# Attention's gate logits in the free columns of a score bank, computed ahead of a step's scores

**Trace summary.** How to read it: one execution, slowest core, us unless ns; L and a number is a source line. 1 busy time by engine, 2 the same in 40 slices (tenths; PEclk the granted TensorE clock), 3 DMA queues, 4 the chain that set the end, 5 groups by cost and what they waited for, 6 DMA issues and landing times. The chain is left out here.

```text
span 1035.9 us, 23988 instructions
## 1 busy us (share of the span) xinstructions
PE 960.2 (93%) x5870; PEld 775.9 (75%) x5871; DVE 485.5 (47%) x1714; ACT 483.8 (47%) x1164; POOL 233.7 (23%) x355
## 2 busy tenths in 40 slices
PE   5999999993899999999999999569999999999995
PEld 3777777772688788888888888458888888888884
DVE  4778778777356334562536632725111151111132
ACT  5878888883345234363535533415222252222251
POOL 2234334431112111111221311311111111121221
PEclk7999999997999999999999999889999999999998
DMA  5233332352663311542335510148111142111110
GB/s 179 77 123 117 124 116 100 123 195 94 228 223 123 110 42 46 180 160 77 113 126 197 192 35 32 46 141 317 42 42 50 41 163 79 41 41 41 41 42 1
DMA packets 45124, 110.36 MB, mean 107 GB/s; under 512 B 5932, under 2 KB 6812, under 8 KB 45088
## 3 DMA queue, kind: packets, MB, share of 16 engines
q1 hardware_dynamic: 36064, 86.91, 24.6%
q0 software_dynamic: 8880, 22.43, 5.9%
q10 hardware_dynamic: 144, 0.60, 0.2%
HBM read 86.32 MB, written 25.46 MB: 108 GB/s over the span
## 5 line engine op out<-in xcount | busy, mean ns | idle before, releaser
L990 PE MATMUL h_ps<-slots,xhi 128*128 (+1 forms) x440 | 180.8, 411 | 5.2 <-DVE xlo L1142 4.8
L990 PE MATMUL y_ps<-slots,hThi 128*128 x440 | 180.9, 411 | 3.9 <-DVE hTlo L1198 3.9
L992 PE MATMUL y_ps<-slots,hTlo 128*128 x440 | 174.0, 395 | 0.0
L991 PE MATMUL y_ps<-slots,hThi 128*128 x440 | 173.8, 395 | 0.0
L991 PE MATMUL h_ps<-slots,xhi 128*128 (+1 forms) x440 | 173.6, 395 | 0.0
L992 PE MATMUL h_ps<-slots,xlo 128*128 (+1 forms) x440 | 173.4, 394 | 0.0
L1198 DVE TENSOR_TENSOR hTlo<-hT_ps,hThi 128x512 fp32r<-128x512 f32 x110 | 70.9, 686 | 181.1 <-ACT hThi L1121 181.0
L1090 ACT ACTIVATE hid<-h_ps 128x512 f32<-128x512 f32 x110 | 65.9, 599 | 191.7 <-PE h_ps L992 191.7
L1142 DVE TENSOR_TENSOR xlo<-x_ps,xhi 128x512 fp32r<-128x512 f32 x57 | 39.4, 691 | 240.2 <-ACT xhi L1096 240.0
L1116 ACT ACTIVATE yrow<-y_ps,paybuf 128x512 f32<-128x512 f32 x55 | 37.9, 688 | 216.7 <-PE y_ps L992 216.7
L848 DVE TENSOR_TENSOR slots<-staging,slots 128x1024 f32 (+1 forms) x96 | 113.8, 1243 | 6.3 <-ACT slots L842 3.9
(11 more groups left out here) (186 smaller groups left out, 1495.4 us busy)
## 6 DMA issues: line engine op xcount, KB each, us to landing
staging<-in_w SPq DMA_DIRECT2D x48, 1024.0 KB, 5.7
xin<-bucket SPq DMA_DIRECT2D x57, 256.0 KB, 2.7
raw<-in_qk SPq DMA_DIRECT2D x24, 520.0 KB, 3.5
values<-in_v SPq DMA_DIRECT2D x24, 256.0 KB, 3.7
bucket<-zeros POOLq DMA_DIRECT2D x10, 264.0 KB, 2.3
bucket<-zeros SPq DMA_DIRECT2D x6, 264.0 KB, 2.9
paybuf<-bucket POOLq DMA_DIRECT2D x55, 8.0 KB, 2.1
consts<-in_consts ACTq DMA_DIRECT2D x1, 584.0 KB, 5.7
```

What stands on the lines that cost most here:

```text
L990: pe.matmul(out, lhs_hi[:, c, :], hi, start=(start and k == 0), stop=False, skip_group_check=True)
L991: pe.matmul(out, lhs_hi[:, c, :], lo, start=False, stop=False, skip_group_check=True)
L992: mm = pe.matmul(out, lhs_lo[:, c, :], hi, start=False, stop=(stop and k == len(chunks) - 1), skip_group_check=True)
```

**Timings so far.**

- time, median of 3 runs: 1041.56 us (1040.56 to 1042.9)
- the profiled execution: 1037.5 us, span 1035.9 us
- gates of attention (line L392), first and last start: 35.3 and 243.1 us
- TensorE busy, 150 to 200 us: 47.76 of 50 us
- VectorE and ScalarE busy, same stretch: 39.90 and 41.02 us
- granted TensorE clock, 60 to 200 us: 1.00
- TensorE waits of the gate for VectorE's sinkT: 7.6 us in all, 20 times, longest 1.1 us
- TensorE waits of the row transposes (L384) for ScalarE's oT: 4.9 us in all, 7 times, longest 1.1 us

**Reference program.**

```python
# attention, B=4 batches, H=8 heads, S=768 rows, head size 64
scores = scale * q @ k.T
keep = is_sink | in_window                    # first 4 keys, and the last 128 up to the row
a = softmax(where(keep, scores, -1e9))
x = (a @ v), heads side by side               # 3072 rows x 512
# two mixtures of 8 experts, one after the other; each row goes to its best expert
logits = x @ w_gate                           # the second adds a bias by modality
gate = softmax(logits)[best]
out = gate * (relu(x @ w1[best]) @ w2[best])
```

**Patch.** The logits move from `attn_misc` to columns of the second bank of score tile 0 that the scores leave free (`KEYS` and up). `gate` is emitted ahead of `scores` of its step and waits for the exponentials that have read the tile's last scores, no longer for the sink columns. The sink transpose no longer waits for the logits' copy; `scores` of a block's first step does.

```diff
-    sink_ps, logit_ps, ranks_ps = (m_ps[0:3 * H * NSINK, 0:P], m_ps[:, 256:256 + H * E],
+    sink_ps, logit_ps, ranks_ps = (m_ps[0:3 * H * NSINK, 0:P], s_ps[0][:, 1, KEYS:KEYS + H * E],
                                    s_ps[1][:, 0, KEYS:KEYS + E])
-    logits_wide = m_ps[:, 256:256 + GATE_COLS]
+    logits_wide = s_ps[0][:, 1, KEYS:KEYS + GATE_COLS]
...
         def scores(s, b):
...
+            if k == 0 and has(b, s - 12):
+                pe.wait_ge(logits_out, b * NBLK + (g - 2))
             if has(b, s - 2):
                 pe.wait_ge(probs_ready, b * STEPS + (s - 1))
...
         def turn(j, b):
...
                 if has(b, 4 * g - 1):
                     pe.wait_ge(sink_ready, b * NBLK + g)
-                if has(b, 4 * (g - 2)):
-                    pe.wait_ge(logits_out, b * NBLK + (g - 1))
                 pe.wait_ge(sink_gathered, b * NBLK + (g + 1))
...
         def gate(g, b):
             pe.wait_ge(oT_ready, b * NBLK + (g + 1))
-            if has(b, 4 * g + 7):
-                pe.wait_ge(sink_ready, b * NBLK + (g + 2))
+            pe.wait_ge(probs_ready, b * STEPS + (4 * g + 9) if has(b, 4 * g + 10) else B * STEPS)
...
         def step(s, b):
+            if s % 4 == 2 and has(b, s - 7):
+                gate((s - 7) // 4, b)
             if has(b, s):
                 scores(s, b)
...
             if s % 4 == 0 and has(b, s - 5):
                 turn_rows((s - 5) // 4, b)
-            if s % 4 == 2 and has(b, s - 7):
-                gate((s - 7) // 4, b)
```

**Predicted.** The prediction took a chain over three engines, as tight as TensorE, to bound attention: blocks of 9.73 us instead of 9.30, 20 x 0.43 = 8.6 us lost. It forecast 1049.5 us, between 1043 and 1054 us.

**After the run.** Change in run time: +1.0%.

The changed kernel takes 1051.81 us (median of 4 runs, 1049.36 to 1054.32) against 1041.06 us before (median of 4 runs, 1038.88 to 1042.9). The ratio is 1.0105, with a 95% interval of 1.0078 to 1.0131: slower by about 1%, or 10.8 us between the medians.

What follows compares the result with a forecast made beforehand.

Steps and rivals of the forecast that it cites:

- the 7.6 us of waits for sinkT: TensorE's regular wait ahead of the gate, 0.23 us each, 7.6 us in 20 blocks; the change was to remove it.
- another chain over VectorE and ScalarE: In attention, a chain over three engines claimed as tight as TensorE, whose block took 9.30 us.
- The forecast block: Four attention steps after the change: 1.89 + 1.88 + 3.04 + 2.92 = 9.73 us, against 9.30 us before.
- its gate and scores: Gate then third-step scores, 1.70 us, plus 0.19 us: VectorE's pass begins 1.89 us after the mark, instead of 1.33.
- VectorE's stretch between the two passes: VectorE's stretch from its pass over the third step's scores to its next pass, put at 1.88 us.
- 20 blocks with a loss of 0.43 us: VectorE's pass 0.56 us later, 0.13 us absorbed by slack; 0.43 us lost in some 20 blocks, 8.6 us.
- those with short scores: The first blocks of each batch, with shorter scores, left out of the 20 blocks counted for the loss.
- a wait that the forecast put at nothing: The new wait of scores for the logits' copy, claimed to end in time.
- The strongest way to the other side: VectorE's small-operation order or ScalarE's gaps absorb the delay; TensorE loses 7.6 us of waits: about 1035 us; faster, chance 0.09.
- the new columns or their wait: Rival cause from the follow-ups: shared bank or scores' wait for the logits' copy; moving seat then gains nothing, about 1052 us; no chance given.

**Why the prediction was right.**

**The main cause.** The kernel went from 1041.06 to 1051.81 us because the change puts the gate's 1.09 us of matmuls ahead of the third step's scores. VectorE's pass over those scores starts 1.92 us after the block's mark (the start of TensorE's first instruction of the third step) instead of 1.33. Of the 1.09 us about 0.5 us cost nothing, because in the kernel before VectorE was not waiting for the scores: they ended at 200.28, and VectorE came to them only behind its own sinkT, which ended at 200.95.

```profile
200.00 0.28 PE L314 MATMUL scores<-k_hi,q_lo 64*128 64x260 f32 x2
...
200.67 0.28 DVE L581 TENSOR_TENSOR sinkT<-attn_misc,sinkT 32x128 fp32r<-32x128 f32 x1 [0.69 <-ACT sinkT L474]
```

The other 0.59 us go on: VectorE takes its work in order and the 0.13 us of slack before its next pass is soon used up, so the fourth step's exponentials, then ScalarE's copy oT, then TensorE's transposes of oT come later. A block takes 9.79 to 9.81 us instead of 9.30. With the scores later by 0.58 us (the step's transposes put ahead of them in the kernel before), by 1.09 us (the change) and by 1.53 us (the change and the transposes), VectorE's pass came 0.09, 0.59 and 1.03 us later, and the block grew by 0, 0.5 and 0.94 us; the last of these kernels measured 1.0219 times the time of before. Moving five small VectorE operations out of that chain, with everything else of the change kept, let the fourth step's pass begin 0.51 us sooner, and brought the block to 9.46 us and the kernel from 1.0105 to 1.0042 times the time of before. The gate in its new place with its old columns took 11.21 us a block, in one run.

**The wait that was removed.** The forecast said that the 7.6 us of waits for sinkT go, and that they are worth nothing, because another chain over VectorE and ScalarE already took as long as TensorE. Right: they are gone, and the waits for oT rose from 4.9 to 17.2 us. The old kernel had just enough slack, as the delay of 0.58 us in it shows: the block stayed at 9.30 us.

**The size.** The forecast block was 9.73 us, the measured one 9.79 to 9.81: its gate and scores took 1.92 instead of 1.89 us, and VectorE's stretch between the two passes 1.92 instead of 1.88. The forecast counted 20 blocks with a loss of 0.43 us and none for those with short scores. Over six consecutive blocks (one batch) the gates' starts are 57.18 us apart instead of 54.96, a loss of 2.22 us; over the 23 intervals between 24 gates that is 23 / 6 x 2.22 = 8.5 us, beside the 8.6 us of the forecast. That the two agree so closely is in part luck. Three of the six blocks lose about 0.5 us each, more than forecast. Those with short scores, which the forecast left out, change in both directions (9.63 and 8.10 us instead of 8.81 and 8.88). The block behind them takes 10.03 to 10.05 us instead of 9.30; it is the one in which `scores` waits 0.36 us for the logits' copy, a wait that the forecast put at nothing.

**What the sum left out.** The measured medians are 10.8 us apart, and in the two profiled executions the last gate starts 14.2 us later (256.57 instead of 242.37; the profiled execution before took 1037.5 us, below its median). Much of the rest over the 8.5 us lies in stretches in which TensorE's clock was low, and the forecast had no term for the clock. Windows of the changed kernel (stretch, length, busy of PE, PEld, DVE, ACT, POOL, clock, DMA share, GB/s):

```profile
72.00:198.00 126.00, 116.17 (x1166) 90.06 (x1164) 96.53 (x451) 98.07 (x362) 43.14 (x84) 1.00 0.32 113
198.00:204.00 6.00, 5.63 (x55) 4.27 (x54) 4.85 (x25) 4.24 (x17) 2.08 (x5) 1.00 0.39 132
204.00:210.00 6.00, 5.09 (x42) 3.81 (x42) 4.45 (x18) 4.69 (x16) 1.59 (x3) 0.72 0.39 130
242.00:246.00 4.00, 3.08 (x34) 2.37 (x32) 2.85 (x18) 3.55 (x12) 1.00 (x1) 1.00 0.44 115
246.00:254.00 8.00, 6.69 (x42) 5.66 (x44) 5.69 (x15) 5.04 (x11) 0.78 (x4) 0.57 0.29 110
```

In the block that starts at 198.74 TensorE waited 0.36 and 0.91 us, then ran partly at 1.2 GHz, and the block took 11.51 us where the same block of two other batches takes 10.03 to 10.05: 1.5 us. The waits alone do not settle it, for those two blocks had the same two waits and kept a granted clock of 1.00 (the first pair of rows is from one of them, the second pair from the slow block; the transposes show the clock by their length):

```profile
89.39 0.39 PE L316 MATMUL scores<-k_hi,q_hi 64*128 64x260 f32 x2 [0.37 <-ACT head_logits L485]
...
91.51 0.65 PE L384 MATMUL turned<-consts,oT 128*128 128x128 f32 x4 [0.91 <-ACT oT L479]
...
203.74 0.39 PE L316 MATMUL scores<-k_hi,q_hi 64*128 64x260 f32 x2 [0.36 <-ACT head_logits L485]
...
205.86 1.09 PE L384 MATMUL turned<-consts,oT 128*128 128x128 f32 x4 [0.91 <-ACT oT L479]
```

Near the end of attention TensorE waited 1.88 us for oT, the mean clock fell to 0.57, and the interval between gates took 12.06 us instead of 9.41, 2.65 us more (its first part is the longer wait, not clock). With the five small VectorE operations moved as well, this interval was still 12.05 us. The kernel before had 1.00 from 66 to 240 us. The Trainium skill, TensorE: Matmul & The Clock Gate, section "A second HAM failure mode: psum-queue depth-cycling", says of a bf16 kernel that short, frequent idle moments between groups of matmuls made the clock swing between its levels. By that rule this trace agrees only in part: the clock fell behind short waits in the block at 198.74, but not behind the same waits in two other blocks, and not behind the single waits of 0.67 us in the ordinary ones. No run here separates the clock's share from run to run, so the split of the last 2 us between the medians is open.

**The rivals.** The strongest way to the other side, that the gaps of VectorE and ScalarE absorb the delay and 1035 us come out, fell: VectorE's gap ahead of the fourth step's pass was 0.13 us, and ScalarE's idle time came to lie ahead of the third step's exponentials, where it does not help. That the new columns or their wait cost the time is bounded: TensorE waited 1.5 us for the logits' copy in all, and a kernel that kept both got more than half of the loss back. The new columns with the gate in its old place were not tried, so what they alone are worth stays open. Nor was the move of the five VectorE operations tried in the kernel before; there VectorE's pass over the fourth step's scores began 0.19 us after those scores ended, as it did wherever it had waited for them, so little could be gained by it.

**What to carry to other kernels.**

A wait that shows ahead of an instruction is only worth its length if no other chain through the loop takes as long. Add up the loop once per engine and once through the chain that crosses engines before moving work to hide a wait. Work that nothing awaits soon, as this gate's, belongs behind the producer of a chain in the same step, not ahead of it: 1.09 us ahead of the scores cost 0.5 us a block, and small VectorE operations, moved off the chain so that it was 0.51 us shorter, brought about 0.35 us of it back.

**What the runs showed of the hardware that was not expected.**

The same waits did not bring the same clock. In the changed kernel three blocks (from 84.39, 141.57 and 198.74 us) had waits of 0.36 to 0.37 and 0.90 to 0.91 us at the same places; the first two kept a granted clock of 1.00, and in the third it fell to a mean of 0.72 over 6 us, which made the block 1.5 us longer. With the transposes also put ahead, three such blocks had waits of 0.91 to 0.92 and 0.90 to 0.91 us; two took 11.67 and 11.73 us with stretches at 1.2 GHz, the third 10.24 us at full clock. The waits do not tell them apart.

Moving transposes by 0.58 us in the third step of the old kernel left an ordinary block's time as it was. Yet its profiled execution stayed at 1.2 GHz from 24 to 36 us, where the kernel before had 0.88 and 1.00, its first gate came 2.9 us later, and the kernel measured 1.0037 times the time of before. The clock at the start differed among the other kernels too: 0.92 and 0.72 in the same two stretches with the change alone, 0.50 and 0.65 with the small VectorE operations moved as well.
